# Top-k attention with a mixture of experts: the values matrix padded to 128 columns, or left at 65

### Which function is being tuned?

```
def _attn_ref(q, k, v):                      # q, k, v: (4, 8, 576, 64), float32
    scores = (1 / sqrt(64)) * q @ k.T
    kth = np.partition(scores, -32, axis=-1)[..., -32:-31]
    scores = np.where(scores >= kth, scores, -1e9)
    attn = np.exp(scores - scores.max(-1, keepdims=True))
    attn = attn / (attn.sum(-1, keepdims=True) + 1e-09)
    return attn @ v

def _moe_ref(x, w_gate, w_noise, noise, w1, w2):   # x: (2304, 512); 8 experts, 512 -> 1024 -> 512
    noisy = x @ w_gate + log1p(exp(x @ w_noise)) * noise
    top2 = the two best experts of each row; top2_w = their softmax weights
    out[row] += top2_w * (relu(x[row] @ w1[e]) @ w2[e])      # for both experts of the row
```

### What does the change do?

The values tile of each of the two buffers goes from 128 columns to the 65 that are used (64 features and the ones); it takes the place of an unused tile of the same size, so that no other tile moves. The zeros behind the ones column, and GpSimd's two memsets that wrote them, are gone, and the queue of the value loads waits for two memsets and not for four. The attention product is 65 columns wide and not 128. The number of matmuls and their weights (the transposed probabilities) stay.

```
-        spare = sb("spare", [P, 4 * (KB + 1) * (HD + 1)])
+        vA = [sb(f"vA{u}", [P, 2, KB + 1, HD + 1]) for u in range(2)]
...
-        vA = [sb(f"vA{u}", [P, 2, KB + 1, P]) for u in range(2)]
...
-            sp.wait_ge(ones_ready, 4)
+            sp.wait_ge(ones_ready, 2)
...
-            for u in range(2):
-                nc.gpsimd.memset(vA[u][:, :, :, HD:HD + 1], 1.0).then_inc(ones_ready, 1)
-                nc.gpsimd.memset(vA[u][:, :, :, HD + 1:P], 0.0).then_inc(ones_ready, 1)
+            nc.gpsimd.memset(vA[0][:, :, :, HD:HD + 1], 1.0).then_inc(ones_ready, 1)
+            nc.gpsimd.memset(vA[1][:, :, :, HD:HD + 1], 1.0).then_inc(ones_ready, 1)
...
-                            mm = nc.tensor.matmul(ps_o[a:z, 0:P], pT[0:rows, s % 2, c * P + a:c * P + z],
+                            mm = nc.tensor.matmul(ps_o[a:z, 0:HD + 1], pT[0:rows, s % 2, c * P + a:c * P + z],
                                                   vA[u][0:rows, h, c, :], start=(c == 0), stop=(c == KB))
```

### Where does the old version spend its time?

The page is one execution under the profiler, slowest core; times in us unless marked ns, Lnnn a source line. Parts: engine busy times, 40 slices in busy tenths (PEclk is TensorE's granted clock), DMA queues, the critical chain, the costliest instruction groups (busy, mean ns, idle before and its releaser), DMA issues.

```text
span 1310.6 us, 20173 instructions
## 1 busy us (share of the span) xinstructions
PE 1089.4 (83%) x5919; PEld 902.8 (69%) x5920; DVE 920.3 (70%) x1790; ACT 585.2 (45%) x1249; POOL 741.2 (57%) x602
## 2 busy tenths in 40 slices
PE   4777777787876787777778389999999999999997
PEld 3556666676665666666667278878888888788886
DVE  7999999999999999999998862425242424242221
ACT  3555556555555555555555342424242424242221
POOL 4878777778787778787874113334343433342222
PEclk7988898889889988887998589999999999999999
DMA  7502210221122012201200144343333424211120
GB/s 236 167 10 55 55 31 25 55 55 29 27 55 55 23 33 55 55 15 41 55 10 14 37 172 166 110 136 109 131 124 123 140 96 163 78 56 62 54 66 1
DMA packets 78047, 97.63 MB, mean 74 GB/s; under 512 B 47839, under 2 KB 47839, under 8 KB 77986
## 3 DMA queue, kind: packets, MB, share of 16 engines
q1 hardware_dynamic: 67346, 66.12, 16.6%
q0 software_dynamic: 10320, 30.16, 7.1%
q10 hardware_dynamic: 320, 0.59, 0.2%
HBM read 79.80 MB, written 20.71 MB: 77 GB/s over the span
## 4 chain that ended last, share of the span: by engine, by line
DVE 54%; PE 31%; DMA 10%; issue 2%; POOL 2%; ACT 1%; POOLq 0%; DVEq 0%; SPq 0%
DVE work L722 23%; DVE top L728 21%; PE ps_o L1126 14%; PE ps_h L1100 12%; DVE top L714 7%; DMA out<-y_sb,out_rows 4%; DMA prev<-out,out_rows 3%; DMA xin<-x_dram,tile_rows 2%; PE ps_s L1111 2%; PE ps_x L1083 1%; PE ps_o L1034 1%; POOL out_rows L490 1%; DVE y_sb L919 1%; DVE o_rec L750 0%; DVE W L850 0%
## 5 line engine op out<-in xcount | busy, mean ns | idle before, releaser
L1034 PE MATMUL ps_o<-vA,pT 128*128 128x128 f32 (+3 forms) x1600 | 282.6, 322 | 58.0 <-ACT pT L596 57.9
L452 POOL TENSOR_SCALAR probs<-scores,top 128x576 f32<-128x576 f32 x142 | 244.7, 1723 | 140.8 <-DVE top L728 113.9
L1034 PEld LDWEIGHTS ps_o<-vA,pT 128*128 128x128 f32 (+3 forms) x1600 | 227.1, 204 | 116.0 <-ACT pT L596 88.4
L728 DVE MAX8 top<-work 128x8 f32<-128x576 f32 x432 | 304.6, 746 | 0.0
L1126 PE MATMUL ps_o<-W,hh 128*128 x688 | 223.9, 397 | 5.2 <-DVE hl L904 5.2
L1100 PE MATMUL ps_h<-W,xh 128*128 (+1 forms) x688 | 224.7, 398 | 1.4 <-DVE xl L883 1.4
L722 DVE MATCH_REPLACE8 work<-top,work 128x576 f32<-128x576 f32 x288 | 211.6, 742 | 0.0
L456 POOL TENSOR_TENSOR probs<-probs,expd 128x576 f32<-128x576 f32 x142 | 199.8, 1407 | 11.8
L1009 PE MATMUL ps_p<-ident,probs 128*128 128x128 f32 x576 | 106.0, 313 | 110.1 <-POOL probs L456 108.7
L919 DVE SCALAR_TENSOR_TENSOR y_sb<-ps_o,slot_weight,prev 128x512 f32<-128x512 f32 x43 | 32.3, 751 | 220.5 <-PE ps_o L1126 116.3
L501 POOL DMA_INDIRECT out<-y_sb,out_rows x43 | 52.2, 1213 | 214.3 <-DVE y_sb L919 205.6
(11 more groups left out here) (146 smaller groups left out, 1630.1 us busy)
## 6 DMA issues: line engine op xcount, KB each, us to landing
raw<-w SPq DMA_DIRECT2D x16, 2048.0 KB, 9.3
q_raw<-q_t SPq DMA_DIRECT2D x64, 144.0 KB, 2.9
k_raw<-k_t SPq DMA_DIRECT2D x60, 144.0 KB, 3.0
out<-zeros SPq DMA_DIRECT2D x18, 256.0 KB
vA<-v SPq DMA_DIRECT2D x32, 128.0 KB, 2.4
x_dram<-o_fin SPq DMA_DIRECT2D x32, 128.0 KB, 2.2
xin<-x_dram,tile_rows POOLq DMA_INDIRECT x43, 3.4
prev<-out,out_rows POOLq DMA_INDIRECT x43, 3.3
```

Source lines behind the costliest of these rows:

```text
L452: nc.gpsimd.tensor_scalar(probs[:, s % PRING, :], scores[:, s % RING, :], top[:, s % RING, ROUNDS - 1, 7:8], None, ALU.is_ge).then_inc(mas ...
L728: nc.vector.max(top[:, r, n + 1, :], work[:, a, :])\
L1034: mm = nc.tensor.matmul(ps_o[a:z, 0:P], pT[0:rows, s % 2, c * P + a:c * P + z], vA[u][0:rows, h, c, :], start=(c == 0), stop=(c == KB))
```

### How long did it take before?

| | before |
|---|---|
| median of 3 executions | 1311.42 us |
| the profiled execution | 1312.3 us, span 1310.6 us |
| PE (TensorE) busy | 1089.4 us, 83% of the span |
| PEld (its weight loads) | 902.8 us, 69% |
| DVE (VectorE) | 920.3 us, 70% |
| ACT (ScalarE) | 585.2 us, 45% |
| POOL (GpSimd) | 741.2 us, 57% |
| attention product, line 1034 | 1600 passes, 282.6 us busy |

### Faster or slower?

New time over old: 1.0063, so slower.

The kernel became slower: 1321.61 us (median of 6 executions, 1318.83 to 1322.36) against 1312.81 us for the kernel before, executed beside it (6, 1311.16 to 1313.88). The ratio of these two medians is 1.0067; over all 23 executions of the kernel after that are on record (1318.28 to 1325.17 us) the ratio is 1.0063, with a 95% interval of 1.0051 to 1.0077. The prediction was no change, at 1310.5 us.

What follows compares the result with a forecast made beforehand. VectorE's search was taken to bound the attention stage until near 713 us. At its end, 0.74 us recovered plus 0.2 us from the last two steps' products, about 0.9 us of 1311.4, gave 1310.5 us, between 1308.3 and 1312.9.

Steps and rivals of the forecast that it cites:

- VectorE is the limit of the attention stage: Attention stage: VectorE's search for the 32nd largest score sets the pace, so a cheaper product moves almost nothing until near 713 us.
- The weight loads stay: Attention product: only moving columns are cut, not weight loads, saving an estimated 0.1 us in a usual step of 10 passes.
- The last middle tile: End of the attention steps: a product of 20 passes, 4.40 us at a low clock, gets up to 0.9 us shorter.
- the 0.74 us: End of attention: VectorE's product was out near 713.56 us, its transposes started at 714.30; a shorter middle tile recovers this.
- the tail: End of the attention steps, the only part on the path: expected to get about 0.9 us shorter.
- The clock stays as it is: TensorE: an unstated assumption that durations from the old kernel's rows, at its granted clock, still hold after the cut.
- the sum: Whole kernel: 0.74 us recovered plus 0.2 us from the products of the last two steps, about 0.9 us saved.
- The strongest way to the other side: TensorE, less busy, may be granted less clock; whole tail at half clock adds some 4 us: 1315 us; slower 0.10.

### Why was the prediction wrong?

The main cause: the narrower product pushed fewer columns through TensorE, and TensorE was granted the lower clock more often. The mean clock between 200 and 400 us fell from 0.87 to 0.70, and between 700 and 720 us, in the last attention steps, from 0.83 and 1.00 to 0.50. There TensorE is what everything waits for, and that stretch ended 8.2 us later; the span grew by 7.9 us, the median by 8.8 us (1312.81 to 1321.61 us). This is shown three ways. With the width alone changed, in the old padded tile, the kernel took 1.0076 of before; with the new packed tile and the old width 1.0002; and with the old width in the last 9 of 144 steps only, 1.0002. That last kernel also shows where the clock matters: its mean clock over the whole span was as low as that of the kernel after (0.81 to 0.85 against 0.80 to 0.84), yet it took the time of before. That it is the columns which the clock followed rests on a pair of runs: with a useless matmul of 315 columns in each step the clock between 200 and 400 us was 0.85, with the same matmul of 16 columns 0.68.

Point by point:

- *VectorE is the limit of the attention stage, so a cheaper product moves almost nothing there.* Right, and right for a slower TensorE too: VectorE was busy 199.83 of 200 us before and after. With 65 columns in the first 135 steps, at a clock of 0.73, no time was lost. But the margin was thin. One more useless matmul of 16 columns in each step, at half clock, made TensorE's step 5.7 us against VectorE's 4.8, and that kernel took 1344.2 us against 1313.1 for the kernel before.
- *The weight loads stay, so 63 columns fewer save little: 0.1 us in a usual step.* Right: at the full clock a usual product went from 1.57 to 1.47 us (its loads from 1.38 to 1.33).
- *The last middle tile (64 rows of either head, so twenty passes with weight loads of 64 columns) ran at half clock and gets up to 0.9 us shorter. This recovers the 0.74 us by which TensorE's transposes started late behind VectorE's product, and the tail gains 0.9 us.* The saving in the tile was sized too small. At half clock throughout, a middle tile took 5.09 us with 128 columns (packed tile, old width) and 3.00 us with 65, which is 2.1 us less and not 0.9. At the full clock it took 2.82 us in the kernel before and 1.80 us in the run with 315 useless columns, 1.0 us less and not 0.45. The prediction had taken the tile at the full clock for 20 loads of 106 ns, 2.1 us, and had read the 4.40 us of its last middle tile as half clock, though the clock there was 0.56 and then 0.66. Even so the saving gained nothing: the tile began 1.7 us later, because the product before it took 2.59 us at half clock and not 1.57, and it ended at 706.64 us where it had ended at 706.32. The wait of 0.74 us was real. With the old width in the last nine steps the last middle tile ran at the full clock, the transposes started 0.05 us behind VectorE's product, and the last product was copied out at 719.67 us and not at 721.04.
- *The clock stays as it is.* This is the step that failed. It was the silent premise of the sum: every duration was taken from rows at the old kernel's clock. In its place the runs showed that the clock went down with the cut itself, to 0.50 over the last steps, and that this cost 8.2 us where the sum had a gain of 0.9.
- *The strongest way to the other side: a less busy TensorE is granted less, and the tail at half clock adds some 4 us.* The mechanism named here is the one that happened, at odds given as 1 in 10. Its price was half of what was measured. The prediction doesn't show how it comes to 4 us, and the only rows that it names for it are of the product's own passes; but at half clock the transposes and the router's matmuls of that stretch get longer too: from the router's twelve matmuls to the last product the work took 15.8 us and not 9.3, already 6.5 us more, and 1.7 us had been lost ahead of it.

The Trainium skill, in "TensorE: Matmul & The Clock Gate", section "Part 1: The HAM clock gate", says that "the default state is throttled, and activity releases the throttle". The traces agree in direction: with less to do between 200 and 400 us TensorE had a clock of 0.70 and not 0.87, and with useless work added it had 0.85. But the busy time of the profile does not tell the clock. After the change TensorE shows as busy for 10.00 of 10.00 us in two stretches running, 710 to 720 and 720 to 730 us, and the clock stood at 0.50 in both; before the change it was busy for 9.26 us of the first, at 1.00.

What stays open: why five scatters in the expert stage lasted about 0.7 us longer each when a matmul was added to every attention step (of 315 columns or of 16), and why most executions of the run with 315 useless columns took longer than the one profiled. It also stays open why the clock of the kernel after, at 0.80 to 0.88 between 670 and 700 us, fell just there; only one execution of each kernel has a trace. The scatters don't bear on the change itself, whose expert stage took 550.4 us against 550.7.

### What carries over to other kernels?

Before you cut work from TensorE, look at its granted clock in the stretches where it is not the limit, and at what it does just behind them: here an engine that idled between waits and was granted 0.87 lost more by the clock than the cut saved. Ask first whether the cut part sets the pace at all; here the weight loads set most of it, so the 63 unused columns cost only 0.1 us in a usual product, and with them the clock was higher. If the narrow form is wanted, keep the wide one for the last steps before TensorE becomes the limit: nine wide steps of 144 were enough here, to come back to the time of before and not to beat it.

### What did the runs show of the hardware that was not expected?

- A TensorE that the profile shows busy without a gap for 20 us stayed at 0.50 of its clock. Its work was passes of 65 and of 16 columns, most of them behind 128-column weight loads, with transposes between.
- The same extra instruction in each step did opposite things by its width. In the kernel with the narrow product, a matmul of 315 columns went with a clock of 0.85 between 200 and 400 us, one of 16 columns with 0.68 (0.70 without any), and the kernels took 1.0052 and 1.0206 of before.
- The 63 columns less were worth 0.1 us in a product of ten passes with 128-column weight loads, and 1.0 us (at half clock 2.1 us) in one of twenty passes with 64-column loads.
- The clock at the end of the steps also differs between kernels of equal time. With the old width in the packed tile the profiled execution had 0.75 between 710 and 720 us and copied its last product at 724.41 us, where the kernel before had 1.00 and 721.04. The kernel before itself spread over 1310.23 to 1319.35 us in 25 executions; the traces do not tell how much of that is this clock.
